# First pair's query copy on ScalarE and its loads without the fills; three normalisations of a pair ahead of the exponential

**Profile.** One profiled execution on the slowest core, in us unless ns is written; L12 is line 12 of the kernel. 1 busy time (PEld: TensorE's weight loads), 2 busy tenths in 40 slices (PEclk: granted clock), 3 DMA queues, 4 the chain that ended last, 5 costly groups with the idle time before them and its releaser, 6 DMA issues.

```text
span 1168.6 us, 20521 instructions
## 1 busy us (share of the span) xinstructions
PE 1114.5 (95%) x6856; PEld 1007.6 (86%) x6857; DVE 521.1 (45%) x1173; ACT 415.3 (36%) x819; POOL 342.7 (29%) x346
## 2 busy tenths in 40 slices
PE   4999999999999939999999999999999999999996
PEld 4999999999999927888888888898989989898995
DVE  5777777777777672232222323360322214031110
ACT  3776777767777621121111112330211102021110
POOL 1222222200000019588769995000101010010000
PEclk9999999999999959999999999999999999999998
DMA  8222232222231417946355545000101010010000
GB/s 233 55 62 51 51 74 67 61 51 51 71 71 39 156 45 253 342 144 232 127 197 180 185 147 171 35 21 19 37 10 45 1 36 18 18 36 9 19 1 27
DMA packets 101921, 100.65 MB, mean 86 GB/s; under 512 B 62784, under 2 KB 72000, under 8 KB 101376
## 3 DMA queue, kind: packets, MB, share of 16 engines
q1 hardware_dynamic: 88896, 71.31, 20.2%
q0 software_dynamic: 4880, 16.00, 4.4%
q10 hardware_dynamic: 8112, 12.89, 3.5%
HBM read 73.43 MB, written 22.03 MB: 82 GB/s over the span
## 4 chain that ended last, share of the span: by engine, by line
PE 90%; DVE 2%; issue 2%; ACT 2%; POOL 0%; DVEq 0%
PE pvo L669 13%; PE ptr L656 6%; PE scores L907 6%; PE scores L909 6%; PE scores L908 6%; PE scores L821 4%; PE ptr L821 4%; PE scores L823 4%; PE ptr L823 4%; PE scores L822 4%; PE ptr L822 4%; PE scores L646 3%; PE scores L647 3%; PE bankx L821 3%; PE pvo L821 3%; PE bankx L823 3%
## 5 line engine op out<-in xcount | busy, mean ns | idle before, releaser
L669 PE MATMUL pvo<-v_raw,pT 128*128 128x64 f32 (+1 forms) x1440 | 184.1, 275 | 8.0 <-ACT x_pair L970 7.3
L669 PEld LDWEIGHTS pvo<-v_raw,pT 128*128 128x128 f32 x1440 | 172.2, 192 | 21.2 <-issue 19.5
L1146 DVE SCALAR_TENSOR_TENSOR p_sb<-scores,thr,e_sb 128x576 f32<-128x576 f32 x144 | 117.8, 818 | 75.0 <-ACT e_sb L945 72.7
L1109 ACT ACTIVATE hTc<-scores 128x384 fp32r<-128x384 f32 x96 | 46.7, 491 | 253.6 <-PE scores L909 248.4
L907 PE MATMUL scores<-xnT,w_hl 128*128 128x384 f32 x384 | 129.4, 337 | 0.0
L908 PE MATMUL scores<-xnT,w_hl 128*128 128x384 f32 x384 | 129.3, 337 | 0.0
L909 PE MATMUL scores<-xnT,w_hl 128*128 128x384 f32 x384 | 129.3, 337 | 0.0
L552 POOL TENSOR_TENSOR w_hl<-w_raw,w_hl 128x4096 fp32r<-128x4096 f32 x14 | 126.7, 9052 | 1.1
L945 ACT ACTIVATE e_sb<-scores,negm 128x576 f32<-128x576 f32 x144 | 106.9, 742 | 55.2 <-DVE negm L1137 52.5
L488 POOL TENSOR_TENSOR thr<-neg_tau,negm 128x1 f32<-128x1 f32 x144 | 27.3, 190 | 331.4 <-DVE negm L1137 331.4
L622 POOL DMA_INDIRECT out<-xm x18 | 17.7, 983 | 361.0 <-DVE xm L1445 361.0
(11 more groups left out here) (211 smaller groups left out, 2094.3 us busy)
## 6 DMA issues: line engine op xcount, KB each, us to landing
w_raw<-in_moe_w SPq DMA_DIRECT2D x16, 2048.0 KB, 9.4
w_raw<-in_moe_w_ch SPq DMA_DIRECT2D x4, 2048.0 KB, 9.0
y_sorted<-y_sb ACTq DMA_DIRECT2D x25, 256.5 KB, 3.4
x_sorted<-ring SPq DMA_DIRECT2D x23, 256.0 KB, 5.7
xg<-x_sorted ACTq DMA_DIRECT2D x23, 256.0 KB, 5.8
q1T<-q1T SPq DMA_DIRECT2D x32, 144.0 KB, 2.4
q_raw<-in_q SPq DMA_DIRECT2D x32, 128.0 KB, 2.4
v_raw<-in_v SPq DMA_DIRECT2D x32, 128.0 KB, 2.4
```

The lines of the kernel that those rows point to most:

```text
L669: mm = pe.matmul(pvo[:, 0:width], pT[:, (par + i) % 2, c, :], v_raw[:, par, c, heads, :].rearrange("p h d -> p (h d)"), start=(c == 0), st ...
L1146: dve.scalar_tensor_tensor(p_sb[:, i % 3, 0:S].rearrange("p (a c) -> p a c", **two), scores[:, (par + i) % 2, :, 0:HALF], thr[:, m:m + 1], ...
```

**Starting point.**

| what | value |
|---|---|
| time, median of 3 | 1170.28 us (1170.18 to 1171.83) |
| the profiled execution | 1170.34 us, span 1168.6 us |
| TensorE busy | 1114.5 us (95%) |
| VectorE, ScalarE, GpSimd busy | 521.1, 415.3, 342.7 us |
| TensorE busy in 0 to 13, 13 to 22, 22 to 34 us | 2.37, 4.93, 11.74 us |
| TensorE busy in 61 to 250 us (pairs in the loop) | 185.12 of 189 us |
| TensorE's granted clock in these stretches | 1.00 |
| first transposes on TensorE | at 6.36 us, after a wait for the loads of q |
| last of the fills (memsets) on VectorE | ends at 5.91 us |

**Task.**

```python
scores = scale * np.matmul(q, k.transpose(0, 1, 3, 2))        # 4 x 8 heads, 576 x 576, head_dim 64
thresh = np.max(scores, axis=-1, keepdims=True) - tau
scores = np.where(scores >= thresh, scores, -1000000000.0)
scores = scores - np.max(scores, axis=-1, keepdims=True)
attn = np.exp(scores)
attn = attn / (np.sum(attn, axis=-1, keepdims=True) + 1e-09)
return np.matmul(attn, v).astype(np.float32)
...
h = np.maximum(x[b, s] @ w1[e], 0.0)
out[b, s] = p[e] * (h @ w2[e])
...
ch = np.maximum(xn @ w_ch1, 0.0) @ w_ch2
return (x + ch).astype(np.float32)
```

**Change tried.** The first pair's loads of k and q no longer wait for the memsets, except the short tail loads, which write where a memset does. The first pair's second copy of `q1T` is made by two ScalarE copies instead of two DMAs, and TensorE's first scores wait for these; the small routing weights are waited for at step 7 of the first pair instead of after its first scores. In steps 1, 3 and 4 of a pair that prepares another, ScalarE normalises the tile that it would otherwise normalise at the beginning of the next step; it does so ahead of the exponential.

```diff
+        s_first = sem("s_first")
...
-        def load_heads(eng, src, dst, hp, par):
+        def load_heads(eng, src, dst, hp, par, zeroes=0):
...
+            ge(eng, s_zero, zeroes)
             eng.dma_start(dst[0:TAIL, par, NJ - 1, :, :],
                           pair[:, BODY:S, :].rearrange("h p d -> p h d")).then_inc(s_qk[par], 16)
...
+            load_heads(sp, q_h, q_raw, 0, 0, 1)
+            sp.dma_start(tau_sb[:, :], tau.unsqueeze(0).broadcast_to([P, 1])).then_inc(s_tau, 16)
             sp.wait_ge(s_zero, 3)
-            load_heads(sp, q_h, q_raw, 0, 0)
-            sp.dma_start(tau_sb[:, :], tau.unsqueeze(0).broadcast_to([P, 1])).then_inc(s_tau, 16)
             load_v(0, 0)
...
-            second_copy(0, 0)
             load_expert(0, 0)
             load_expert(0, 1)
...
                 if i == 0:
                     pe.wait_ge(s_xfree, (hp + 1) * len(PREP))
-                    pe.wait_ge(s_dup[par], (hp // 2 + 1) * 32)
+                    if isinstance(hp, int) and hp == 0:
+                        pe.wait_ge(s_first, 2)
+                    elif par == 0:
+                        pe.wait_ge(s_dup[0], (hp // 2) * 32)
+                    else:
+                        pe.wait_ge(s_dup[1], (hp // 2 + 1) * 32)
...
             score_tile(0, 0, 0)
-            pe.wait_ge(s_small, 48)
...
+                    if not has_prev and i == 7:
+                        pe.wait_ge(s_small, 48)
...
-            act.wait_ge(s_zero, 2)
-            load_heads(act, k_h, k_raw, 0, 0)
+            load_heads(act, k_h, k_raw, 0, 0, 2)
...
+            act.wait_ge(s_xhi, HI_STEPS)
+            act.copy(q1T[B_ROWS, 0, 0:S], q1T[A_ROWS, 0, 0:S]).then_inc(s_first, 1)
+            act.copy(q1T[A_ROWS, 0, TAIL_B:], q1T[B_ROWS, 0, TAIL_B:]).then_inc(s_first, 1)
+
+            LONG_STEPS = (SLOT["k"] + 1, SLOT["q"] + 1, SLOT["tails"])
 
             def step(hp, par, has_tiles, has_prev, has_prep):
                 for i in range(NT):
-                    if has_prev if i < 3 else has_tiles:
+                    taken = has_prep and i - 1 in LONG_STEPS
+                    if not taken and (has_prev if i < 3 else has_tiles):
                         normalise(*back(hp, i, par, 3))
                     if has_prev if i < 1 else has_tiles:
                         take_transposes(*back(hp, i, par, 1))
                     for use in PREP:
                         if has_prep and i == SLOT[use] + 1:
                             high(hp + 1, use, 1 - par, bankx, 1)
+                    if has_prep and i in LONG_STEPS and (has_prev if i < 2 else has_tiles):
+                        normalise(*back(hp, i, par, 2))
```

**Forecast.** TensorE was taken to set the pace from about 18 us until attention ends near 400 us. 1170.3 - 4.5 (start) - 6 (pairs) = 1159.8 us, range 1156.5 to 1164.5.

**Effect.** Faster: a run takes 0.89% less time than it did.

| | before | after |
|---|---|---|
| median (range), 4 runs each | 1170.32 us (1170.18 to 1171.83) | 1159.63 us (1159.20 to 1163.02) |
| ratio | | 0.9911, 95% interval 0.9893 to 0.9928 |
| span of the profiled execution | 1168.6 us | 1161.3 us |
| TensorE busy, by the profile's page | 1114.5 us | 1114.5 us |

The change takes 10.7 us off.

The account below looks back on a forecast made before the run.

Parts of the forecast that it names:

- The start: Start of attention: ScalarE copies replace the DMA duplicating q1T, plus earlier loads and a moved small-weights wait; about 4.5 us gained.
- The copies: First pair's start: ScalarE copies of 64x576, 0.68 us each, both ending near 12.1; 4.3 us gained.
- the earlier loads: First pair's start: first transposes, at 6.36, start earlier only until the fills end at 5.9; priced at 0.3 us.
- The pairs: Attention pairs: TensorE waits 7.3 us for the normalisation, 28 times 0.26 us; 6 us of it expected to stay gained.
- the pv bank comes free: Shown step of a pair: normalising first frees the only pvo bank near 219.4, before TensorE's transposes end.
- The step that failed: Attention pairs: normalising first should remove both of TensorE's normalisation waits per pair, 0.26 us each.
- the third normalisation put early: Third long step of a pair: normalising before the exponential has no wait to win there.
- The price of a wait: Attention pairs: each TensorE wait for the normalisation counted at 0.26 us, 28 of them making 7.3 us.
- The way to slower: 45 long steps: ScalarE waits for pv before the exponential, mask chain loses 0.35 us each, 16 us; near 1174, slower 0.04.
- Nothing after attention changes: Stretch after attention: claimed unchanged, following TensorE's end; no gain or loss counted.

**Why the prediction was right, and where its steps were not.**

The main cause: two separate gains in attention. The first pair's scores start 4.40 us earlier (11.99 us instead of 16.39) because ScalarE, not two DMAs, makes the second copy of the queries; with the new start alone the kernel took 1166.45 us against 1171.14 (ratio 0.9963). In each pair of the loop the product of tile 0 with v no longer waits for ScalarE's normalisation, which also brings forward what the product of tile 2 waits for: a pair takes 23.91 or 24.23 us instead of 24.60 or 24.56; with the three early normalisations alone the kernel took 1164.28 us (ratio 0.9941). The whole took 1159.63 us where 1159.8 was forecast.

- **The start, forecast at 4.5 us: right, 4.40.** The copies were put at 0.68 us each and took 0.67; the earlier loads were put at 0.3 us and moved the first transposes from 6.36 to 6.16. With the DMAs put back into the changed kernel the first scores began at 15.41 us and the ratio was 0.9942 instead of the whole change's 0.9911. The page "ScalarE: Activation LUTs" of the Trainium skill, section "What ACT_TABLE_LOAD costs", gives 186 ns plus 0.833 ns an element for an ACTIVATE with immediate scale and bias. For 576 elements that makes an estimate of 0.67 us; the trace has these copies as CASTs on ScalarE, and their 0.67 agrees.
- **The pairs, forecast at 6 us kept of 7.3 us of waits: the size was right, 6.9 us with the early normalisations alone, and that is luck in part.** The forecast took a wait to cost what its row shows and let at most 1.3 us come back. A wait cost more than its row, and 4.1 us of others came; the two errors go against each other. The loop's pairs are of two kinds in turn; the one went from 24.60 to 23.91 us, the other from 24.56 to 24.23. That the pv bank comes free 3.4 us into the pair, before TensorE's transposes end, was right.
- **The step that failed: that two waits of a pair go because each has its own normalisation put early.** The waits stood before the products of tiles 0 and 2, and the second was largely an echo of the first. With only the step after the keys early, the kernel took 1160.88 us, ratio 0.9913, which can't be told from the whole change's 0.9911, and both waits had gone from the rows of the loop. With only the step after the queries early it took 1165.43 us, ratio 0.9949: the wait before tile 2 went, and one of 0.50 us came before tile 3. The first wait made TensorE's next transposes late, these ScalarE's copy of them (7.65 us into the pair before, 7.16 with the step after the keys alone), and behind it the exponential and the normalisation that the second product waited for. The second normalisation put early is not worth nothing: from the transposes to the product of tile 2 it was 0.98 us before, 0.75 with the step after the keys alone and 0.54 with all three. In pairs of the one kind that shows (24.07 us with the step after the keys alone, 23.91 with all three), in the other it does not (24.23 in both).
- **That the third normalisation put early, in step 4, has no wait to win: right in its price, but it does remove one.** Without it TensorE waits before tile 3 in each pair (5.8 us of waits in all, where the whole change has 4.1), yet the kernel has the ratio 0.9908 and pairs of 23.94 and 24.22 us. So a wait in the rows is not a price: the whole change waits before tiles 4 and 5 instead, and the product of tile 5 starts 17.27 us into a pair of the one kind and 17.58 into one of the other, against 17.37 and 17.58 without the third.
- **The price of a wait was read too low.** The rows give 0.23 to 0.28 us of idle time. From the start of the transposes to the start of tile 0's product it was 0.94 us before and 0.54 after, 0.40 us for the wait. Pairs of the kind in which no wait is left lost 0.69 us, where their two rows had 0.54. The rows end a matmul by a model, as matmuls overlap, so a delay can hide in busy time. The Trainium skill's page "Perfetto Trace Analysis", section "Identifying the Most-Contended Engine", says that TensorE's matmul busy share is no good measure of how close a kernel is to roofline. Here it agrees: the kernel with only the step after the keys early shows 1114.8 us busy in an execution of 1160.49 us, the slower one with only the step after the queries early 1110.3 us in one of 1165.59.
- **The way to slower, that ScalarE waits for the product ahead of the exponential and the masks come late, 16 us: it did not come.** In step 1 the exponential started 0.2 us later. In one kind of pair the mask behind it did not: it began 4.03 us into the pair in both kernels, as before it waited for VectorE's own low part of the keys (which ended at 219.99, 3.99 into the pair). In the other kind it began at 4.03 instead of 3.82. In step 4 ScalarE did wait for the product, 0.48 us, but the exponential behind it started no later in its pair. TensorE waited for masks 0.7 us, once, in both kernels. So no price of it is seen. What came back were waits for the normalisation, 4.1 us, before tiles 4 and 5; why they are longer in every second pair was not tried.
- **"Nothing after attention changes": nearly.** In the profiled executions the stretch behind the last product of attention took 757.67 us before (1168.6 - 410.93) and 758.53 after (1161.3 - 402.77); the profiles of the six experiments lie between 757.8 and 759.0. The lead fell from 8.13 to 7.04 us with the first expert tile, where the granted clock averaged 0.93 before and 0.87 after over 21.45 us, behind a stretch in which TensorE was mostly idle (8.12 of 27.62 us busy before).

**What to carry to other kernels.**

Where one bank or buffer chains an engine to another, move what frees it ahead of other work at the first wait of a period, and read the trace again before the next: later waits of the same period can be the echo of the first. Where the periods of a loop alternate, compare those of one kind. Price a wait on TensorE from start to start of the work around it, in a period with and a period without it, and price the whole period by a mark that occurs once in it; the sum of idle rows can miss in either direction. A small copy within the chip that the start of a kernel waits for is cheaper on an engine that is about to be idle (0.67 us for 64x576 here) than through a DMA: the second of the two was issued at 13.76 us, and TensorE started on what it brought 2.63 us later. Look at the place in the DMA queue as well: here the first of the two was issued 2.5 us after its data were ready, and issuing it sooner was not tried.

**What was not expected of the hardware.**

In the profiled execution of the change the granted clock fell to 0.50, the lower level of 1.2 GHz, in the middle of a loop in which TensorE is busy nearly all the time. Windows of 1 us (busy time of PE, PEld, DVE, ACT and POOL with instructions, granted clock, DMA share, GB/s):

```profile
129.00:130.00 1.00, 0.79 (x8) 0.73 (x7) 1.00 (x3) 0.84 (x2) 0.00 (x0) 1.00 0.00 0
...
131.00:132.00 1.00, 1.00 (x9) 1.00 (x10) 0.47 (x2) 0.74 (x2) 0.03 (x1) 1.00 0.00 0
132.00:133.00 1.00, 1.00 (x8) 1.00 (x7) 1.00 (x5) 0.00 (x0) 0.00 (x0) 0.59 0.07 16
133.00:134.00 1.00, 1.00 (x7) 1.00 (x5) 0.24 (x1) 0.61 (x2) 0.68 (x2) 0.50 0.00 0
...
139.00:140.00 1.00, 1.00 (x10) 1.00 (x10) 0.83 (x2) 0.17 (x1) 0.00 (x0) 0.99 0.00 0
```

In the 7 us before the fall TensorE's rows show two idle times, of 0.17 and 0.21 us. The pair in which it fell lasted 27.49 us (111.70 to 139.19) where its like last 24.23: 3.3 us longer, about what this execution took above the other three. The profiles of the six experiments, with the same loop, show no such fall in it. What set it off stays open.
